# Locality bits of an attention stage: split matmuls in two items per pair of heads, or four fp32 matmuls of raw rows in one

**Trace summary.** One profiled execution on the slowest core, in us unless ns is written; L12 is line 12 of the kernel. 1 busy time (PEld: TensorE's weight loads), 2 busy tenths in 40 slices (PEclk: granted clock), 3 DMA queues, 4 the chain that ended last, 5 costly groups with the idle time before them and its releaser, 6 DMA issues.

```text
span 1506.1 us, 19807 instructions
## 1 busy us (share of the span) xinstructions
PE 1498.1 (99%) x7721; PEld 1295.2 (86%) x7721; DVE 705.0 (47%) x1248; ACT 557.4 (37%) x1034; POOL 562.0 (37%) x420
## 2 busy tenths in 40 slices
PE   8999999999999999999999999999999999999999
PEld 7777777888888888999889988999889998899888
DVE  7767763111122466654444544444444444444444
ACT  7777776444453522234123232231222312223221
POOL 5644654444443533315133152331522415324040
PEclk9999999999999999999999999999999999999999
DMA  5443323333221201011010110110101101011011
GB/s 177 128 136 94 108 88 126 99 98 96 94 93 40 73 1 57 7 50 56 1 56 14 43 57 0 57 31 26 56 1 56 43 14 57 1 57 52 5 39 60
DMA packets 38173, 88.32 MB, mean 59 GB/s; under 512 B 4736, under 2 KB 6912, under 8 KB 38080
## 3 DMA queue, kind: packets, MB, share of 16 engines
q1 hardware_dynamic: 37792, 86.92, 18.5%
q10 hardware_dynamic: 288, 0.13, 0.0%
HBM read 74.26 MB, written 3.15 MB: 51 GB/s over the span
## 4 chain that ended last, share of the span: by engine, by line
PE 99%; DVE 1%; DMA 0%; ACT 0%; issue 0%; SPq 0%; ACTq 0%
PE ps L1069 12%; PE ps L1070 12%; PE ps L1068 12%; PE wide_ps L1000 10%; PE wide_ps L1002 10%; PE wide_ps L1001 10%; PE ps L354 5%; PE ps L369 5%; PE wide_ps L654 3%; PE ps L707 3%; PE wide_ps L655 3%; PE ps L708 3%; PE wide_ps L656 3%; PE ps L709 3%; PE wide_ps L310 2%; PE wide_ps L311 2%
## 5 line engine op out<-in xcount | busy, mean ns | idle before, releaser
L1070 PE MATMUL ps<-w_lo,ge_hi 128*128 128x512 f32 x768 | 300.2, 391 | 0.0
L1069 PE MATMUL ps<-w_hi,ge_lo 128*128 128x512 f32 x768 | 299.9, 391 | 0.0
L1068 PE MATMUL ps<-w_hi,ge_hi 128*128 128x512 f32 x768 | 299.4, 390 | 0.0
L947 POOL TENSOR_TENSOR w_lo<-stage_a,w_hi 128x512 fp32r<-128x512 f32 x64 | 63.7, 1016 | 513.6 <-ACT w_hi L1163 513.6
L1343 DVE SCALAR_TENSOR_TENSOR out_sb<-ps,route,out_sb 128x512 f32<-128x512 f32 x168 | 126.1, 751 | 228.4 <-PE ps L1070 228.4
L1199 ACT ACTIVATE ge_hi<-c 128x384 fp32r<-128x384 f32 x192 | 96.9, 525 | 296.3 <-DVE c L1305 167.2
L1070 PEld LDWEIGHTS ps<-w_lo,ge_hi 128*128 128x128 f32 x768 | 144.1, 188 | 30.3
L1069 PEld LDWEIGHTS ps<-w_hi,ge_lo 128*128 128x128 f32 x768 | 144.2, 188 | 28.6
L1068 PEld LDWEIGHTS ps<-w_hi,ge_hi 128*128 128x128 f32 x768 | 144.3, 188 | 28.4
L1000 PE MATMUL wide_ps<-xa_hi,w_hi 128*128 128x384 f32 x448 | 150.5, 336 | 0.1
L1002 PE MATMUL wide_ps<-xa_hi,w_lo 128*128 128x384 f32 x448 | 150.1, 335 | 0.0
(11 more groups left out here) (176 smaller groups left out, 2967.2 us busy)
## 6 DMA issues: line engine op xcount, KB each, us to landing
staged<-slices SPq DMA_DIRECT2D x44, 512.0 KB, 3.6
stage_a<-slices SPq DMA_DIRECT2D x32, 512.0 KB, 5.1
stage_b<-slices SPq DMA_DIRECT2D x64, 256.0 KB, 2.8
k_raw<-k_t SPq DMA_DIRECT2D x15, 384.0 KB, 4.2
q_raw<-q_t SPq DMA_DIRECT2D x13, 384.0 KB, 3.4
v_sb<-v_p SPq DMA_DIRECT2D x16, 192.0 KB, 2.5
out<-out_sb SPq DMA_DIRECT2D x12, 256.0 KB, 2.0
q_mask<-q_st SPq DMA_DIRECT2D x14, 192.0 KB, 4.3
```

The source lines that it names most:

```text
L1068: pe.matmul(bank, ge_hi[:, f, rows], w2_hi[:, f, :], start=(f == 0), stop=False)
L1069: pe.matmul(bank, ge_lo[:, f, rows], w2_hi[:, f, :], start=False, stop=False)
L1070: last = pe.matmul(bank, ge_hi[:, f, rows], w2_lo[:, f, :], start=False, stop=(f == 3))
```

**Starting point.**

| what | value |
|---|---|
| median of three runs | 1508.1 us (1507.07 to 1508.78) |
| the profiled execution: its time / its span | 1507.94 us / 1506.1 us |
| TensorE matmul (PE) busy | 1498.1 us, 99% |
| VectorE (DVE) / ScalarE (ACT) / GpSimd (POOL) busy | 705.0 / 557.4 / 562.0 us |
| chain that ended last | PE 99%, DVE 1% |
| granted TensorE clock, mean | 0.999 of full speed |

**Reference program.**

```python
q_bits = (np.einsum('bhsd,dk->bhsk', q, proj) > 0)      # proj is 64 x 6
k_bits = (np.einsum('bhsd,dk->bhsk', k, proj) > 0)
mask = bucket(q_bits)[:, :, :, None] == bucket(k_bits)[:, :, None, :]
scores = scale * np.matmul(q, k.transpose(0, 1, 3, 2))
scores = np.where(mask, scores, -1000000000.0)
attn = softmax(scores)
return np.matmul(attn, v)
```

**Modification.**

- The split of the projections, the arrays `t_q`, `t_k`, `third_raw` and the copies into `t_q` and `t_k` go. New arrays `q_pair` and `k_pair` hold the raw rows of both heads of a pair in 128 partitions, loaded by four more transfers per pair; `proj_pair` holds the raw projection of 64 columns for both.
- For pairs 1 to 7 the bits are one item instead of two: for each half of the columns one fp32 matmul of the keys into PSUM rows 0 to 63 and one of the queries into rows 64 to 127. It stands in step 7 behind the value matmuls and ahead of the transposes.
- VectorE compares the queries ahead of the copy of that step and the keys behind it.
- In pair 0 the bits are two fp32 matmuls each for queries and keys; the split reads `q_pair` and `k_pair`, and GpSimd does four of its operations.
- `g_rest` is unused and keeps the places of the arrays behind it, up to those behind `pq_lo` and `pk_top`, which go.

```diff
-    t_q = nc.alloc_sbuf_tensor_at("t_q", [P, 2, S], F32R, offset=shared.w_lo_at)
-    t_k = nc.alloc_sbuf_tensor_at("t_k", [P, S], F32R, offset=shared.w_lo_at + 8 * S)
+    q_pair = nc.alloc_sbuf_tensor_at("q_pair", [P, S], F32, offset=shared.w_lo_at)
+    k_pair = nc.alloc_sbuf_tensor_at("k_pair", [P, S], F32, offset=shared.w_lo_at + 4 * S)
...
-    p_raw = sb("p_raw", [P, 2, P])
-    pq_hi = sb("pq_hi", [P, 2, P], F32R)
-    pk_st = sb("pk_st", [P, 2, P], F32R)
+    proj_pair = sb("proj_pair", [P, D])
+    key_consts = sb("key_consts", [P, 6])
+    g_rest = sb("g_rest", [P, 696])
...
-    pq_lo = sb("pq_lo", [P, 2, P], F32R)
-    pk_top = sb("pk_top", [P, 2, P], F32R)
...
   def gpsimd(pool):
+        for j in range(2):
+            ...
+            round_high(pool, q_mask[0:D, j, :], q_pair[half, :], one[half, :]).then_inc(first_copies, 1)
+        ...
+        round_high(pool, k_hi[D:P, 0, :], k_pair[0:D, :], one[0:D, :]).then_inc(first_copies, 1)
+        ...
+        pool.tensor_tensor(k_mask[0:D, 1, :], k_pair[D:P, :], as_f32(k_hi[D:P, 1, :]), ALU.subtract)\
+            .then_inc(first_copies, 1)
...
   def tensor(pe):
-        def bits(pair, side):
...
-                for i, (w, x) in enumerate(parts):
-                    last = pe.matmul(score_ps[item % 2][:, c, 0:HS], w, x, start=(i == 0),
-                                     stop=(i == len(parts) - 1))
+        def bits(pair, item, sides):
+            if item >= 2:
+                pe.wait_ge(items_used, item - 1)
             for c in range(2):
                 cols = slice(c * HS, (c + 1) * HS)
+                for rows, raw in sides:
+                    last = pe.matmul(score_ps[item % 2][rows, c, 0:HS], proj_pair[:, :], raw[:, cols], start=True, stop=True)
             last.then_inc(items_ready, 1)
+
+        def pair_bits(pair):
+            pe.wait_ge(q_pair_loaded, 32 * pair)
+            pe.wait_ge(k_pair_loaded, 32 * pair)
+            bits(pair, bits_item(pair), ((slice(0, D), k_pair), (slice(D, P), q_pair)))
...
             if w >= 1 and i in (1, 3, 5):
                 values(w - 1, i // 2)
+            if s == 7 and pair + 1 < PAIRS:
+                pair_bits(pair + 1)
             turn(n)
             if w >= 1 and i == 3:
                 reciprocals(w - 1)
-            if s == 7 and pair + 1 < PAIRS:
-                bits(pair + 1, 0)
-            if s == 8 and pair + 1 < PAIRS:
-                bits(pair + 1, 1)
...
   def vector(dve, meanwhile):
+            if s == 7 and pair + 1 < PAIRS:
+                query_bits(pair + 1)
             move_right(n)
             if w >= 1 and i == 0:
                 invert(w - 1)
             if s == 7 and pair + 1 < PAIRS:
-                query_bits(pair + 1)
-            if s == 8 and pair + 1 < PAIRS:
                 key_bits(pair + 1)
...
-        dve.memset(as_f32(k_mask[D:P, :, :]), 0.0).then_inc(cleared, 1)
-        dve.memset(as_f32(pk_top[D:P, :, :]), 0.0).then_inc(cleared, 1)
...
   def scalar(act, meanwhile):
-        for i, (dst, src, rows) in enumerate(((q_st, q_raw, D), (k_hi, k_raw, P))):
...
+        top, low = slice(0, D), slice(D, P)
+        for dst, src, loaded in ((q_st[top, 0, :], q_pair[top, :], 0), (q_st[low, 1, :], q_pair[low, :], 1),
+                                 (q_st[top, 1, :], q_pair[low, :], 1), (k_hi[top, 0, :], k_pair[top, :], 2),
+                                 (k_hi[low, 1, :], k_pair[low, :], 3), (k_hi[top, 1, :], k_pair[low, :], 3)):
+            act.wait_ge(first_loaded[loaded], 16)
+            act.activation(dst, src, ACT.Copy).then_inc(first_highs, 1)
```

More of the change, by code:

```diff
@@ L73, in attention @@
     k_raw = nc.alloc_sbuf_tensor_at("k_raw", [P, 2, S], F32, offset=shared.w_hi_at + 8 * S)
-    t_q = nc.alloc_sbuf_tensor_at("t_q", [P, 2, S], F32R, offset=shared.w_lo_at)
-    t_k = nc.alloc_sbuf_tensor_at("t_k", [P, S], F32R, offset=shared.w_lo_at + 8 * S)
-    third_raw = nc.alloc_sbuf_tensor_at("third_raw", [P, 2, S], F32, offset=shared.w_lo_at + 12 * S + 8 * P)
-    pq_both = nc.alloc_sbuf_tensor_at("pq_both", [P, P], F32R, offset=shared.w_lo_at + 12 * S)
-    pk_both = nc.alloc_sbuf_tensor_at("pk_both", [P, P], F32R, offset=shared.w_lo_at + 12 * S + 4 * P)
+    q_pair = nc.alloc_sbuf_tensor_at("q_pair", [P, S], F32, offset=shared.w_lo_at)
+    k_pair = nc.alloc_sbuf_tensor_at("k_pair", [P, S], F32, offset=shared.w_lo_at + 4 * S)
     w_raw = nc.alloc_sbuf_tensor_at("w_raw", [P, 4, 2 * NC], F32, offset=shared.w_lo_at)
@@ L117, in attention @@
     first_loaded = [sem(f"first_loaded{i}") for i in range(4)]
-    proj_ready = sem("proj_ready")
-    proj_highs = sem("proj_highs")
-    cleared = sem("cleared")
+    ident_ready = sem("ident_ready")
+    proj_loaded = sem("proj_loaded")
+    key_consts_loaded = sem("key_consts_loaded")
+    q_pair_loaded = sem("q_pair_loaded")
+    k_pair_loaded = sem("k_pair_loaded")
     eps_set = sem("eps_set")
@@ L125, in attention @@
     first_lows = sem("first_lows")
+    first_copies = sem("first_copies")
+    q_compared = sem("q_compared")
     items_ready = sem("items_ready")
@@ L129, in attention @@
     k_masked = sem("k_masked")
-    t_q_copied = [sem("t_q_copied0"), sem("t_q_copied1")]
-    t_k_copied = sem("t_k_copied")
-    both_made = sem("both_made")
     k_copied = sem("k_copied")
@@ L159, in score_item, with bits_item, parts @@
         pair, s = divmod(n - 2, PS)
-        return 4 + 14 * pair + s + ((s > 7) + (s > 8) if pair + 1 < PAIRS else 0)
-    def bits_item(pair, side):
-        return side if pair == 0 else 4 + 14 * (pair - 1) + (8, 10)[side]
+        return 4 + 13 * pair + s + (s > 7 if pair + 1 < PAIRS else 0)
+    def bits_item(pair):
+        return 4 + 13 * (pair - 1) + 8 if pair else 1
+    def parts(h, n):
+        return 4 * (h - 2) + n
     def pair_scored(pair):
@@ L176, in load_v, with load_pair @@
               .then_inc(v_loaded[(h // 2) % 2], 16)
[L179 to L187, removed]
+        def load_pair(pair, signals):
+            for rows, raw, sems in ((q_pair, q_t, signals[0:2]), (k_pair, k_t, signals[2:4])):
+                for j in range(2):
+                    sp.dma_start(rows[D * j:D * j + D, :], raw[2 * pair + j, 0:D, :]).then_inc(sems[j], 16)
+        load_pair(0, first_loaded)
+        load_qk(2, [heads_loaded[0]] * 2)
         load_qk(3, [heads_loaded[1]] * 2)
@@ L190, in sync @@
             load_v(h)
+        sp.wait_ge(first_copies, 4)
+        sp.wait_ge(first_highs, 6)
+        sp.wait_ge(first_lows, 3)
+        sp.wait_ge(items_ready, bits_item(0) + 1)
+        load_pair(1, [q_pair_loaded] * 2 + [k_pair_loaded] * 2)
         for h in range(2, BH):
-            sp.wait_ge(head_parts, 4 * h + 1)
+            sp.wait_ge(head_parts, parts(h, 1))
             sp.dma_start(as_f32(q_mask[0:D, h % 4, :]), as_f32(q_st[0:D, h % 4, :])).then_inc(q_copied[h % 4], 16)
[L196 to L203, removed]
+            sp.wait_ge(head_parts, parts(h, 4))
             if h + 2 < BH:
@@ L211, in sync @@
             if h % 2 == 1:
-                sp.wait_ge(items_used, bits_item(h // 2, 1) + 1)
+                sp.wait_ge(items_used, bits_item(h // 2) + 1)
                 sp.dma_start(as_f32(k_mask[D:P, h % 4, :]), as_f32(k_mask[D:P, h % 4 - 1, :])).then_inc(k_copied, 16)
-        sp.wait_ge(head_parts, 4 * BH)
-        sp.wait_ge(items_ready, bits_item(PAIRS - 1, 1) + 1)
+                if h // 2 + 1 < PAIRS:
+                    load_pair(h // 2 + 1, [q_pair_loaded] * 2 + [k_pair_loaded] * 2)
+        sp.wait_ge(items_ready, bits_item(PAIRS - 1) + 1)
         for u in range(4):
@@ L224, in gpsimd @@
     def gpsimd(pool):
-        pool.memset(one[:, :], 1.0).then_inc(proj_ready, 1)
-        pool.memset(ident[:, :], 0.0).then_inc(proj_ready, 1)
-        pool.wait_ge(proj_ready, 2)
+        pool.memset(one[:, :], 1.0).then_inc(ident_ready, 1)
+        pool.memset(ident[:, :], 0.0).then_inc(ident_ready, 1)
+        pool.wait_ge(ident_ready, 2)
         pool.affine_select(out=ident[:, :], in_=ident[:, :], compare_op=ALU.not_equal, fill=1.0,
[L229 to L236, removed]
+                           base=0, pattern=[[-1, P]], channel_multiplier=1).then_inc(ident_ready, 1)
+        for j in range(2):
+            pool.wait_ge(first_loaded[j], 16)
+            if j:
+                pool.wait_ge(first_copies, 1)
+            else:
+                pool.wait_ge(ident_ready, 3)
+            half = slice(D * j, D * j + D)
+            round_high(pool, q_mask[0:D, j, :], q_pair[half, :], one[half, :]).then_inc(first_copies, 1)
+        pool.wait_ge(first_loaded[2], 16)
+        pool.wait_ge(first_copies, 2)
+        round_high(pool, k_hi[D:P, 0, :], k_pair[0:D, :], one[0:D, :]).then_inc(first_copies, 1)
+        pool.wait_ge(first_highs, 5)
+        pool.wait_ge(first_copies, 3)
+        pool.tensor_tensor(k_mask[0:D, 1, :], k_pair[D:P, :], as_f32(k_hi[D:P, 1, :]), ALU.subtract)\
+            .then_inc(first_copies, 1)
+        pool.wait_ge(first_copies, 4)
         def split(h):
```

(100 more changed lines are left out.)

**Effect.** The edit hardly moved the run time (+0.18%).

| what | before | after |
|---|---|---|
| median of 16 runs | 1507.88 us (1506.91 to 1509.48) | 1510.06 us (1509.63 to 1513.0) |
| ratio after / before, 95% interval | | 1.0018 [1.0011, 1.0024] |
| profiled execution: time / span | 1507.94 / 1506.1 us | 1512.76 / 1510.7 us |
| granted TensorE clock, mean of that execution | 0.999 | 0.998 |

The profiled execution of the changed kernel is one of its longer ones: 2.7 us over the median. What it has more lies in its first 20 us, as the part on why the prediction was wrong works out.

The account below looks back on a forecast made before the run. TensorE was taken to set the time inside the heads (99% of the chain), its saving lost to a VectorE-ScalarE chain. 1508.1 + 2.7 (later pairs) - 3.6 (start) was given as about 1507; predicted 1506.8 us, range 1501.5 to 1510.5.

Parts of the forecast that it names:

- TensorE's saving: Heads, each later pair: four fp32 matmuls replace twelve in TensorE's queue, 0.83 us less, seven times, 5.8 us, expected to be lost.
- The chain that takes it back: Heads, VectorE and ScalarE: both comparisons in a row put the transposes about 10.1 us behind the value matmuls, not 9.75.
- plus 2.7 us for seven pairs: Heads, later pairs: the chain ends each pair about 0.4 us later instead of 0.8 us earlier, 2.7 us over seven.
- the start pays: Start, pair 0: bits need only loads, not the split halves, so first scores come at about 10.3 us, 3.6 us earlier.
- a row on ScalarE, six copies and a mask: Start: six ScalarE copies of 0.84 us, then a mask of 0.9, lead to first scores at about 10.3 us.
- The counter-case: Late GpSimd copies or k loads, start gives back 1 us, chain costs 0.7 us per pair: 1512 us; slower had chance 0.13.

**Why the prediction was wrong in the sum, and right in each later pair.**

The main cause of the measured outcome: the new bits save TensorE 0.8 us per pair of heads, but both comparisons of a pair now stand in a row on VectorE, ScalarE's query masks come behind them, and TensorE waits for both. Each of seven pairs ends 0.36 us later, 2.5 us in all, and the median rose by 2.2 us (ratio 1.0018 [1.0011, 1.0024]). With the new bits of the later pairs alone put into the old kernel, the start left as it was, the time was 1510.25 us beside 1507.66. With the key comparison and the query masks of six pairs cut to 8 columns the time fell to 1503.15 us, and each pair gained 0.81 us on the kernel before.

**TensorE's saving, right, with some luck in the number.** The forecast was 0.83 us per pair, by setting four fp32 matmuls at the price of a group of value matmuls (1.44 us) against 2.27 us for the twelve removed. With the key comparison and the query masks cut short 0.81 was measured. Its parts were a little off: values and bits together held the queue for 2.73 us, not for 2 x 1.44 = 2.88, and two groups of scores behind them held it for 0.79 and 0.87 us in that run, where it was 0.70 and 0.79 in the kernel before.

**The chain that takes it back, right.** The forecast walked the chain compare, copy, compare, clamp, exponential, masks, copy, and put the transposes behind it 10.1 us after the value matmuls; before the change it was 9.75, and the trace after it has 10.08. So close a fit is in part luck: the way to the first comparison was 0.28 us shorter than forecast (2.92 against 3.2), the two copies 0.23 us longer together. The forecast made of it plus 2.7 us for seven pairs, and 2.5 were measured. Cutting the key comparison alone to 8 columns was worth 0.48 us a pair and cutting the masks alone 0.40, but both together 1.17: they bind one behind the other.

**The start, wrong.** The step that failed is "the start pays": first scores at about 10.3 us, 3.6 us earlier than the 13.93 of the kernel before. It was worth nothing: with the old start and the new pairs the time was 1510.25 us, with the new start 1510.06. The forecast took a row on ScalarE, six copies and a mask, as the chain. In the profile of the changed kernel the chain was VectorE's: from its first subtraction at 5.57 us to the end of the second key comparison at 14.33 it had six operations with no more than 0.04 us between them, and the first scores left at 14.48. Four things made that row late, or the gain small:

- VectorE's first two subtractions of two SBUF arrays, 0.95 and 1.15 us in the kernel before, took 2.17 and 2.11 us beside GpSimd's copies. The forecast put copies on GpSimd and looked only at whether they are done in time. With GpSimd's four operations cut to 8 columns both subtractions took 0.95 us. The time was 1509.00 us, 1.06 less, which the noise doesn't separate from the changed kernel's; at full clock the first scores left 0.50 us earlier for it, at 12.41 instead of 12.91.
- The first scores waited for the second of two key comparisons, since the count of free buffers, which the query comparison raised before, is now raised by two at that comparison. The whole change has this (`then_inc(items_used, 2)`), the shortened diff doesn't show it, and the prediction didn't follow it.
- ScalarE issues four small loads instead of two ahead of its table load, so its first copy starts at 4.69 us, not at 3.96. With the two loads of constants moved to SyncE and the wait for the second comparison taken out as well, the first scores left at 10.74 us and the time was 1507.41, 1.6 us less again. These two were changed together; by the rows the comparison is worth some 0.9 and the copy 0.6.
- The yardstick was too late. The kernel before ran its start at half clock from 8 to 10 us in the profile; with the old start and the new pairs, at full clock and with four small GpSimd operations fewer, the first clamp, which is VectorE's first work on the scores, came at 13.52 instead of 14.91 us. At full clock the changed start had it at 13.88: it is no earlier at all.

The working had two slips besides. Its sum, 1508.1 + 2.7 - 3.6, is 1507.2 us, and the forecast was given as 1506.8; six copies of 0.84 and a mask of 0.9 behind 3.96 make 9.9 us, not 10.3.

**Why the profile shows more than the median.** The profiled execution of the changed kernel took 1512.76 us. The kernel with the query masks of six later pairs cut to 8 columns has the very same start, and its execution kept a granted clock of 1.00. Beside it the profiled one was 3.07 us behind from the fourth clamp on. About half of this came ahead of the first scores, which left at 14.48 instead of 12.91 us: VectorE's first subtraction took 2.17 us instead of 0.95, and the third 1.40 instead of 1.05, both beside GpSimd. The rest, 1.50 us, came at the lower clock: TensorE had no matmul for 3.81 us, the granted clock was 0.50 from 14 to 18 us, and the first clamp came 1.65 us behind the first scores, not 0.97. Without the 3.07 us the time would be 1509.69, and eight of the 16 runs lie between 1509.63 and 1509.73.

The counter-case was named (a start that gives back only 1 us, and 1512 us) but its conditions, late copies on GpSimd or late loads of k, were only in part the ones that came, and the 0.7 us per pair that it put on the chain were 0.36.

**What to carry to other kernels.**

When work goes from one engine's queue into a single item, follow what consumes it: two consumers that stood in two steps and now stand in one make a new chain, and the whole saving can go there, even where the engines that form it are busy for less than half of the span. Walk that chain in order with the durations of the rows; here that gave 10.1 us where 10.08 were measured. For a start, do the same on every engine, also for the release counts of buffers and for what a second engine does to the first one's durations, and take the time to compare with from an execution whose clock is known.

**What the runs showed of the hardware.**

VectorE and GpSimd slow each other, and which one pays differs from one execution to the next. In the profile of the changed kernel GpSimd's first two copies took 3.06 us together and VectorE's first subtraction 2.17. In the run with ScalarE's query masks of six later pairs cut to 8 columns, whose start is the same, the copies took longer, 3.87 us, and the first subtraction was short. The start of that run, all engines:

```profile
3.98 3.87 POOL L44 TENSOR_TENSOR q_mask<-q_pair,one 64x768 fp32r<-64x768 f32 x2 [2.47 <-DMA q_pair<-q_t]
...
5.56 0.95 DVE L496 TENSOR_TENSOR q_st<-q_pair,q_st 64x768 fp32r<-64x768 f32 x1 [4.53 <-ACT q_st L600]
...
6.55 2.11 DVE L498 TENSOR_TENSOR q_st<-q_pair,q_st 64x768 fp32r<-64x768 f32 x1
...
8.69 1.02 DVE L429 TENSOR_SCALAR q_bits<-wide_ps,mask_rows 64x768 bf16<-64x768 f32 x1
...
12.91 0.41 PE L310 MATMUL wide_ps<-k_hi,q_st 128*128 128x384 f32 x1 [1.69 <-DVE k_mask L429]
...
13.88 0.96 DVE L423 TENSOR_SCALAR_CACHE_REDUCE prob<-wide_ps 128x768 f32<-128x768 f32 x1 [1.12 <-PE wide_ps L311]
```

The Trainium skill, SBUF — State Buffer, section "Who interferes with whom", says that a VectorE instruction with two SBUF inputs contends with a GpSimd instruction that reads SBUF; its section "SBUF: two separate sides" says that the one that begins first has the shared port pair for its whole length. These rows agree: 0.95 us against 2.11 and 2.17. In the profile of the changed kernel the first subtraction began at 5.57 and GpSimd's two copies ended at 6.92; to wait for that end and then run for 0.95 would be 2.30 us, an estimate from these rows, beside 2.17 measured. The section "Who interferes with whom" also says that a VectorE instruction with one SBUF input at most doesn't contend, outside some fast modes; the comparisons, whose input is in PSUM, took 1.02 us beside GpSimd's copies here (8.69, with a copy from 7.99 to 9.99) as without them (90.02 in the changed kernel).

Two fp32 matmuls into one half of the PSUM rows cost as much as four that alternate between the halves: in the start of the changed kernel the two of the queries alone held the queue from 6.01 to 7.45, 1.44 us (1.86 and 2.00 us in two other executions of such a start), and in the later pairs eight such matmuls (values and bits) held it for 2.73. There a matmul of the keys and one of the queries start 0.01 us apart (88.44 and 88.45).

The granted clock was 0.50 in the first scores of one execution of a start and 1.00 in another of the same start. TensorE had stood idle for 3.81 us ahead of these scores in the one and for 1.69 in the other. What decides the clock was not tried.
